# First token group of an attention + two-FFN kernel: q re-tiled into its own place, two PSUM bank sets, later rounding of g's last tile

## The edit

- q of group 0 is copied by tiles into four new places (`q_tiles`, in room of x_hi that is not yet used) and no longer over k, so the copy waits for q alone and not for the kv product. For the first pair q is loaded ahead of k and v. GpSimd makes all four pairs' copies first, ahead of all weights and rests.
- q of group 1 is loaded by tiles by the DMA itself (runs of 64 elements), so its copies on GpSimd and ScalarE go. Its loads are started only after the last q of group 0 is in.
- The transposes and products of alternate head pairs use alternate sets of three banks (0 to 2, 3 to 5); kv and q of pair h+1 stand before the wait for the norm of pair h. Nine matmuls on the identity matrix are put in at the start.
- In the first pair of the layer, the halves 3 and 6 are rounded and split in another order.
- GpSimd's sums for later segments are made in four pieces of 128x288.
- In the first layer, `g_round` and `g_rest` of g's last tile move from the end of pair pp to behind `part(u, 0)` (ScalarE) and behind two flushes (VectorE) of pair pp+1.

```diff
@@ -72,10 +72,15 @@
-    FIRST_ROUNDS = ((0, 0), (7, 0), (0, 1), (7, 1), (3, 0), (3, 1), (6, 0), (6, 1), (5,), (1,), (2,), (4,))
-    POOL_RESTS = (((0, 0), (7, 0), (0, 1), (7, 1), (5, 0), (5, 1)), (3, 6))
-    DVE_RESTS = (((3, 0), (3, 1), (6, 0), (6, 1), (2, 0), (2, 1), (1, 0), (1, 1), (4, 0), (4, 1)),
+    FIRST_ROUNDS = ((0, 0), (7, 0), (0, 1), (7, 1), (3, 0), (6, 0), (3, 1), (6, 1), (5,), (1,), (2,), (4,))
+    POOL_RESTS = (((0, 0), (0, 1), (7, 0), (7, 1), (5, 0), (5, 1)), (3, 6))
+    DVE_RESTS = (((3, 0), (6, 0), (3, 1), (6, 1), (2, 0), (2, 1), (1, 0), (1, 1), (4, 0), (4, 1)),
                  (0, 1, 2, 4, 5))
+    PIECES = [(c, slice(s * PART, (s + 1) * PART)) for c in range(2) for s in range(2)]
+    WARM = 9
@@ -98,7 +103,10 @@
         eps_col = sb("eps_col", [P, 4], F32)
+        xhi_at = spot[0]
         x_hi = sb("x_hi", [P, STEPS, 2, SEQ], F32R)
+        q_tiles = [sb(f"q_tiles{h}", [P, 2 * SEQ], F32, xhi_at + n * 2 * SEQ * 4) for h, n in enumerate((1, 2, 5, 3))]
         xlo_at = spot[0]
@@ -269,6 +277,19 @@
+        def head_by_tiles(h, bb, odd):
+            dst = kvq[0][bb * HALF:(bb + 1) * HALF, 2, :].rearrange("p (t h d) -> p t h d", h=2, d=HD)[:, :, odd, :]
+            return dst, q[2 + bb, 2 * h + odd].rearrange("(p t) d -> p t d", t=ROWS)
+        def by_tiles(G, h, t):
+            return (kvq[0][:, 2, :] if G else q_tiles[h][:])[:, t * P:(t + 1) * P]
+        def load_order(h):
+            return (0, 1, 2) if h else (2, 0, 1)
@@ -307,6 +328,10 @@
+        def first_bank(h, j):
+            return JS * (h % 2) + j
@@ -390,24 +415,28 @@
-                buf, _ = staged(1, h)
...
                 sp.wait_ge(qT_mm, JS * (before + 1))
-                for which in range(3):
+                for which in range(2):
                     for bb in range(2):
-                        sp.dma_start(*heads(1, h, which, bb)).then_inc(q_in[buf] if which == 2 else kv_in[buf], 16)
+                        sp.dma_start(*heads(1, h, which, bb)).then_inc(kv_in[0], 16)
+                for bb in range(2):
+                    for odd in range(2):
+                        sp.dma_start(*head_by_tiles(h, bb, odd)).then_inc(q_in[0], 16)
             for h in range(PAIRS):
-                for which in range(3):
+                for which in load_order(h):
                     sp.dma_start(*heads(0, h, which, 0)).then_inc(q_in[h] if which == 2 else kv_in[h], 16)
...
+            sp.wait_ge(q_in[PAIRS - 1], 32)
             load_heads(0)
@@ -505,28 +534,22 @@
-                def turned(G, h):
+                for h in range(PAIRS):
                     for j in range(JS):
-                        by_tiles(G, h, j)
-                turned(0, 0)
-                turned(0, 1)
-                turned(0, 2)
+                        turned(h, j)
                 b11, b12, b21, b22 = quarters(0)
...
                 half_rest(0, 0)
+                half_rest(0, 1)
+                split(1, PLAIN_SLOT[1], b12)
                 half_rest(7, 0)
-                turned(0, 3)
-                split(1, PLAIN_SLOT[1], b12)
+                half_rest(7, 1)
                 split(2, PLAIN_SLOT[2], b21)
-                half_rest(0, 1)
-                half_rest(7, 1)
                 split(3, PLAIN_SLOT[3], b22)
...
                 half_sum(2, 0)
-                turned(1, 0)
                 half_rest(5, 0)
@@ -551,13 +574,11 @@
-            def by_tiles(G, h, j):
-                buf, fill = staged(G, h)
-                pool.wait_ge(kv_mm, PAIRS * G + h + 1)
-                pool.wait_ge(q_in[buf], 32 * fill)
-                dst = kvq[buf][:, 0, :].rearrange("p (t h d) -> p t h d", h=2, d=HD)[:, 3 * j:3 * j + 3]
-                src = kvq[buf][:, 2, :].rearrange("p (h t d) -> p t h d", h=2, d=HD)[:, 3 * j:3 * j + 3]
+            def turned(h, j):
+                pool.wait_ge(q_in[h], 32)
+                dst = q_tiles[h].rearrange("p (t h d) -> p t h d", h=2, d=HD)[:, 3 * j:3 * j + 3]
+                src = kvq[h][:, 2, :].rearrange("p (h t d) -> p t h d", h=2, d=HD)[:, 3 * j:3 * j + 3]
                 nc.gpsimd.tensor_copy(dst, src).then_inc(q_ready, 1)
@@ -567,15 +588,15 @@
                                  4: (s4, a12, s2, ALU.subtract), 5: (s3, a11, a21, ALU.subtract)}[n]
-                nc.gpsimd.tensor_tensor(dst, a, b, op).then_inc(side_sum, 1)
+                for c, part in PIECES:
+                    add = nc.gpsimd.tensor_tensor(dst[:, c, part], a[:, c, part], b[:, c, part], op)
+                add.then_inc(side_sum, 1)
...
                 pool.wait_ge(x_high, x_rounded(seg, n))
-                for c in range(2):
-                    for part in (slice(0, PART), slice(PART, SEQ)):
-                        op = nc.gpsimd.tensor_tensor(x_lo[:, n, c, part], operand(seg, n)[:, c, part],
-                                                     x_hi[:, n, c, part].bitcast(F32), ALU.subtract)
+                for c, part in PIECES:
+                    op = nc.gpsimd.tensor_tensor(x_lo[:, n, c, part], operand(seg, n)[:, c, part],
+                                                 x_hi[:, n, c, part].bitcast(F32), ALU.subtract)
                 op.then_inc(side_ready, 1)
@@ -649,12 +670,13 @@
                 i = UNITS * G + JS * h + j
-                buf, _ = staged(G, h)
-                pe.wait_ge(q_ready, i + 1)
+                if G:
+                    pe.wait_ge(q_in[0], 32 + 64 * (h + 1))
+                else:
+                    pe.wait_ge(q_ready, i + 1)
                 wait_turn(bank)
                 for n in range(3):
-                    t = 3 * j + n
-                    mm = pe.transpose(ps[:, bank, n * P:(n + 1) * P], kvq[buf][:, 0, t * P:(t + 1) * P], ident[:])
+                    mm = pe.transpose(ps[:, bank, n * P:(n + 1) * P], by_tiles(G, h, 3 * j + n), ident[:])
                 mm.then_inc(qT_mm, 1)
@@ -872,22 +894,21 @@
             pe.wait_ge(consts, 3)
+            for _ in range(WARM):
+                pe.matmul(ps[:, BANK_D, 0:P], ident[:], ident[:], start=True, stop=True)
+            for j in range(JS):
+                q_turn(0, 0, j, first_bank(0, j))
             kv(0, 0)
-            for j in range(JS):
-                q_turn(0, 0, j, j)
             for h in range(PAIRS):
...
                     if h:
-                        o_turn(0, h - 1, j, j)
-                    q_kv(0, h, j, 3 + j)
-                    if h == 0 and j == 1:
-                        kv(0, 1)
+                        o_turn(0, h - 1, j, first_bank(h - 1, j))
+                    q_kv(0, h, j, first_bank(h, j))
                 if h + 1 < PAIRS:
+                    kv(0, h + 1)
                     for j in range(JS):
-                        q_turn(0, h + 1, j, j)
-                if h + 2 < PAIRS:
-                    kv(0, h + 2)
+                        q_turn(0, h + 1, j, first_bank(h + 1, j))
@@ -908,15 +929,6 @@
         def _(act):
-            def by_tiles(G, h, j):
-                buf, fill = staged(G, h)
-                act.wait_ge(kv_mm, PAIRS * G + h + 1)
-                act.wait_ge(q_in[buf], 32 * fill)
-                dst = kvq[buf][:, 0, :].rearrange("p (t h d) -> p t h d", h=2, d=HD)[:, 3 * j:3 * j + 3]
-                src = kvq[buf][:, 2, :].rearrange("p (h t d) -> p t h d", h=2, d=HD)[:, 3 * j:3 * j + 3]
-                nc.scalar.copy(dst, src).then_inc(q_ready, 1)
@@ -971,10 +983,7 @@
                 if not evict:
-                    if a == 0 and h:
-                        for j in range(JS):
-                            by_tiles(1, h, j)
-                    elif a == 7:
+                    if a == 7:
                         root(1, h)
@@ -1061,9 +1070,8 @@
                 half_round(3, 1)
+                half_round(6, 1)
                 attend(0, True)
-                half_round(6, 0)
-                half_round(6, 1)
                 first_round(5)
@@ -1109,6 +1117,8 @@
                 part(u, 0)
+                if pp > 2:
+                    g_round(pp - 1, 3)
                 attend(at, False)
@@ -1138,7 +1148,8 @@
                 sigmoid(pp, 3)
-                g_round(pp, 3)
+                if SEGS[seg_of(pp + 1)][1] == 2:
+                    g_round(pp, 3)
@@ -1174,21 +1185,20 @@
                     if h:
-                        keep(0, h - 1, j, j)
-                    square(0, h, j, 3 + j)
-                    if h == 0 and j == 1:
-                        kv_keep(0, 1)
-                if h == 3:
+                        keep(0, h - 1, j, first_bank(h - 1, j))
+                    square(0, h, j, first_bank(h, j))
+                if h + 1 == PAIRS:
                     half_round(3, 0)
                 root(0, h)
-                if h + 2 < PAIRS:
-                    kv_keep(0, h + 2)
+                if h + 1 < PAIRS:
+                    kv_keep(0, h + 1)
                 if h in (1, 2):
...
             nc.scalar.activation(eps_col[:, 2:3], eps_col[:, 1:2], ACT.Sigmoid)
+            half_round(6, 0)
             for j, bank in enumerate((2, 6, 7)):
```

(22 more changed lines are left out.)

## What the kernel has to compute

```python
# q, k, v: (4, 8, 576, 64)   g_norm: (64,)
kv = einsum('bhsd,bhse->bhde', k, v)
o = einsum('bhsd,bhde->bhse', q, kv)
o = o / sqrt(mean(o * o, -1) + 1e-6) * g_norm
x = o.transpose(0, 2, 1, 3).reshape(2304, 512)
h = x @ w_in                      # 512 x 2048
x = (h * sigmoid(h)) @ w_out      # 2048 x 512
y = ((x @ w_a) * (x @ w_b)) @ w_out2   # 512 x 1536, 512 x 1536, 1536 x 512
```

## Where the time went without the edit

| what | before |
|---|---|
| device time, median of 3 (range) | 918.05 us (916.03 to 919.42) |
| profiled execution: its time, its span | 916.05 us, 914.3 us |
| TensorE matmul busy | 870.5 us (95%) |
| VectorE / ScalarE / GpSimd busy | 524.7 / 285.2 / 621.9 us |
| TensorE busy, 0 to 130 us | 108.1 of 130 us |
| TensorE busy, 130 to 490 us | 345.7 of 360 us |
| mean granted TensorE clock | 0.993 of full speed |

### Its profile

How to read it: one execution, slowest core, us unless ns; L and a number is a source line. 1 busy time by engine, 2 the same in 40 slices (tenths; PEclk the granted TensorE clock), 3 DMA queues, 4 the chain that set the end, 5 groups by cost and what they waited for, 6 DMA issues and landing times.

```text
span 914.3 us, 16965 instructions
## 1 busy us (share of the span) xinstructions
PE 870.5 (95%) x6564; PEld 822.1 (90%) x6564; DVE 524.7 (57%) x816; ACT 285.2 (31%) x479; POOL 621.9 (68%) x887
## 2 busy tenths in 40 slices
PE   4989999999999999999999999999999999999998
PEld 3679889999999999999989999999998999999996
DVE  2576566647886655556683553553565544535535
ACT  2765344444443222223342211211242211211210
POOL 1696436554587767655688877977979877767760
PEclk9999999999999999999999999999999999999999
DMA  9741312310011111111011110210210151111103
GB/s 265 181 111 52 87 40 73 97 47 25 31 40 47 47 48 47 27 43 44 28 47 39 56 47 24 70 47 24 67 50 23 48 150 46 47 47 47 47 24 104
DMA packets 38784, 55.63 MB, mean 61 GB/s; under 512 B 2609, under 2 KB 23089, under 8 KB 38705
## 3 DMA queue, kind: packets, MB, share of 16 engines
q1 hardware_dynamic: 35984, 49.55, 19.1%
q10 hardware_dynamic: 2720, 4.98, 1.9%
HBM read 49.81 MB, written 4.72 MB: 60 GB/s over the span
## 4 chain that ended last, share of the span: by engine, by line
PE 83%; DVE 8%; POOL 2%; issue 2%; ACT 2%; DMA 2%; SPq 1%; ACTq 0%; POOLq 0%; DVEq 0%
PE ps L712 43%; PE ps L776 7%; PE ps L777 6%; PE ps L778 6%; PE ps L798 5%; PE ps L800 5%; PE ps L799 5%; DVE g_lo L1348 2%; DMA kvq<-in_v_dram 2%; PE ps L669 2%; DVE ps L1326 1%; PE ps L679 1%; DVE xy L1362 1%; PE ps L644 1%; PE ps L728 1%
## 5 line engine op out<-in xcount | busy, mean ns | idle before, releaser
L712 PE MATMUL ps<-x_hi,w_hi 128*128 128x288 f32 x1092 | 237.9, 300 | 14.9 <-ACT kept L1029 11.1
L712 PE MATMUL ps<-x_lo,w_hi 128*128 128x288 f32 x1092 | 234.8, 297 | 0.0
L712 PE MATMUL ps<-x_hi,w_lo 128*128 128x288 f32 x1092 | 233.7, 296 | 0.0
L712 PEld LDWEIGHTS ps<-x_hi,w_hi 128*128 128x128 f32 x1092 | 179.3, 189 | 29.2 <-POOL w_lo L449 15.6
L712 PEld LDWEIGHTS ps<-x_hi,w_lo 128*128 128x128 f32 x1092 | 176.9, 190 | 0.0
L712 PEld LDWEIGHTS ps<-x_lo,w_hi 128*128 128x128 f32 x1092 | 175.3, 189 | 0.0
L447 POOL TENSOR_SCALAR w_hi<-wt 128x256 fp32r<-128x256 f32 x156 | 70.2, 450 | 150.3 <-PE ps L712 145.9
L776 PE MATMUL ps<-g_hi,d_hi 128*128 128x288 f32 x512 | 155.1, 303 | 4.5 <-DVE g_lo L1348 2.3
L777 PE MATMUL ps<-g_lo,d_hi 128*128 128x288 f32 x512 | 151.8, 296 | 0.0
L778 PE MATMUL ps<-g_hi,d_lo 128*128 128x288 f32 x512 | 151.7, 296 | 0.0
L1029 ACT COPY kept<-ps 128x576 f32<-128x576 f32 x117 | 75.2, 643 | 244.4 <-PE ps L712 243.8
(11 more groups left out here) (101 smaller groups left out, 1208.6 us busy)
## 6 DMA issues: line engine op xcount, KB each, us to landing
raw<-in_moe_w_out_dram SPq DMA_DIRECT2D x28, 512.0 KB, 3.8
raw<-in_moe_w_in_dram SPq DMA_DIRECT2D x15, 512.0 KB, 3.6
raw<-in_moe_w_a_dram SPq DMA_DIRECT2D x12, 512.0 KB, 3.6
raw<-in_moe_w_b_dram SPq DMA_DIRECT2D x12, 512.0 KB, 3.6
kvq<-in_k_dram SPq DMA_DIRECT2D x12, 288.0 KB, 5.7
kvq<-in_v_dram SPq DMA_DIRECT2D x12, 288.0 KB, 7.2
kvq<-in_q_dram SPq DMA_DIRECT2D x12, 288.0 KB, 9.6
out_dram<-xy SPq DMA_DIRECT2D x27, 128.0 KB, 2.4
```

Of the source, the lines that this page charges most:

```text
L712: mm = pe.matmul(ps[:, bank + s, 0:PART], w, x[:, n, c, s * PART:(s + 1) * PART], start=(begins and first), stop=last, skip_group_check=no ...
```

## A guess before measuring

The prediction took TensorE to bound the kernel, with only its idle time to win; 5 us (first group), 8 us (first layer) and 0.5 us (smaller effects) made 13.5 us, 918.05 - 13.5 = 904.5 us, range 898 to 911 us.

## Timing with the edit

The edit saved 2.3% of the run time.

The changed kernel took 896.34 us (median of four; 895.0 to 897.5) against 917.04 us for the kernel before: ratio 0.977 (95% interval 0.974 to 0.980). Measured once more beside three other kernels it took 898.31 against 917.51 us, ratio 0.979 (0.977 to 0.981). So it is faster by some 20 us, where 13.5 us were forecast.

The account below looks back on a forecast made before the run.

Parts of the forecast that it names:

- TensorE bounds the kernel, and only its idle time can be won: Whole kernel: TensorE is busy for 870.5 of 914.3 us, so a gain can come only from its idle time.
- 8 of the 10.2 us of waits for the partial sum come back: First layer, 250 to 490 us: TensorE waits 10.2 us for the partial sum in `kept`; 8 us were expected back.
- ScalarE rounds g's last tile ahead of that copy: First layer: ScalarE's list has this rounding before the `kept` copy; putting it behind was to bring 8 us.
- the small term: Smaller effects, namely the pieces on GpSimd and the nine matmuls at the start: 0.5 us together.
- 5 us from the first group: First group, last head pair: q's copy no longer waits on GpSimd, last norm 6 to 7 us earlier, 5 us reaching the end.
- The serial part: First group, each pair: product, square, sum, root, inverse and norm stay serial, 5.4 us from third pair's norm to fourth's.
- GpSimd's saved copies: First group, 40 to 60 us: GpSimd loses 1.41 us (last pair) and 1.93 us of copies ahead of its rests.
- The way to the other side: Group 1's q loads and late g tile's readers: 5 us lost at each, time 919 us; within 0.5% 0.06, slower 0.02.
- Nine products at the start: Kernel start: nine matmuls on the identity, counted within the 0.5 us of smaller effects.

## Review

### Why the prediction was right in direction and wrong in size

The forecast was 904.5 us: 13.5 us less than before, 5 us of it from the first group of heads, 8 us from the partial sums in the first layer and 0.5 us from the rest. Measured were 896.34 us against 917.04, so 20.7 us less, and 19.2 us less when both were measured again. The names below: `g` is the activated tile, `g_round` ScalarE's rounded copy of it, `g_rest` VectorE's difference of the two (into `g_lo`), `held` a place in SBUF for a tile, and `kept` ScalarE's copy of a partial sum out of PSUM, which TensorE's next step waits for.

The main cause of the measured outcome is the first layer. With only the two edits there (GpSimd's sums in four pieces; g's last tile rounded behind the next pair's first partial sum) the kernel took 898.49 us against 917.59: 19.1 us, the whole change within its scatter. Two steps failed: the gain in the layer, put at 8 us, was about 18 to 19, and that of the first group, put at 5 us, was 0 to 1.4. With only the rest of the change it took 916.17 against 917.59 us, and 917.77 against 917.51 on a second measurement.

- **TensorE bounds the kernel, and only its idle time can be won:** right for most of it. In the stretch from the first partial sum at 77 us to the same product early in the second layer (418.80 us long before, 400.67 after) its idle time fell from 18.5 to 6.1 us. Its busy time fell too, from 400.35 to 394.58 us, which the step left out. Windows of the kernel before (from and to, length, busy us and instructions of TensorE, its weight loads, VectorE, ScalarE and GpSimd, then the granted clock, the DMA engines' share and GB/s):

```profile
375.00:376.00 1.00, 1.00 (x7) 1.00 (x7) 0.17 (x1) 0.00 (x0) 0.00 (x0) 0.63 0.00 0
376.00:378.00 2.00, 2.00 (x10) 2.00 (x9) 0.00 (x0) 0.64 (x1) 0.95 (x2) 0.50 0.00 0
378.00:379.00 1.00, 1.00 (x7) 1.00 (x6) 0.46 (x1) 0.00 (x0) 0.87 (x2) 0.66 0.00 0
```

  The granted clock is at half (1.2 GHz) for 3.4 us from 375.3 us, just after a stall of 1.81 us that ended at 374.3, and once more for 3.4 us from 402.6 us, after a stall that ended at 401.9. TensorE has work all through both and does half of it, an estimate of 2 x 3.4 / 2 = 3.4 us lost; by the periods of the products it is 1.5 us each. In the kernel after neither these stalls nor these dips are there.
- **8 of the 10.2 us of waits for the partial sum come back:** right by name, and the failing step by size, since it took one name of wait for the whole. These waits fell from 11.1 to 2.4 us, by 8.7. The layer gave 18.1 us in the profiles. The rest is idle time under other names (12.4 - 8.7 = 3.7 us; VectorE's `held` 1.3 us and one of its `g_lo` waits of 1.8 us are gone) and the 5.8 us less busy time, 3.4 us of it by the estimate for the two dips. The other 2.4 us of busy time I can't assign. Set product by product, the 18.1 us fall in three parts: 10.2 us in the five products where a whole GpSimd sum lay over `g_rest` (2.0 to 2.1 us each), 3.0 us behind the two dips, and 4.9 us in small parts of up to 1.6 us, mostly in other products. The pieces alone give the second part and 9.1 us of the first, the later tile alone gives all three.
- **"ScalarE rounds g's last tile ahead of that copy":** right, and the second half of the cause was not seen. That tile was late because VectorE's rest of the tile ahead of it took 2.57 us in place of 0.75, held by GpSimd's whole sum of 2.68 us. The pieces, put at a part of 0.5 us, are worth 13.7 us alone (903.87 against 917.59 us), the later tile 18.7 us alone (898.92), both 19.1 us: two cuts through one chain, either of which takes most of it. Added to the later tile the pieces give 0.4 us, so the small term stands and the 8 us for the later tile are what was mis-sized.
- **5 us from the first group:** wrong; 0 to 1.4 us. The step, that the last pair's norm comes 6 to 7 us earlier once its q no longer waits for GpSimd, and that 5 us of this reach the end, failed in three places. First, kv and q of the next pair filled the wait for the norm in the kernel before already. Its timeline on TensorE between the second pair's last product and the turn of its first norm:

```profile
28.33 0.88 PE L669 MATMUL ps<-kv_sb,qT_sb 128*64 128x128 f32 x12
29.14 1.20 PE L657 MATMUL ps<-ident,kvq 128*128 128x128 f32 x9
30.27 1.28 PE L644 MATMUL ps<-kvq 64*64 64x64 f32 x72
31.62 0.55 PE L679 MATMUL ps<-ident,o_sb 128*128 128x128 f32 x3
```

  Behind the first pair only the last one waited for its q, 0.99 us, and the last norm came 1.0 us earlier after the change (43.22 for 44.22 us). The serial part was also misread: 38.82 us is the third pair's second tile, its first norm started at 37.88 us, so from that norm to the fourth's it was 6.3 us and not 5.4. In the kernel after it was 7.1 us, with VectorE's copy of the next pair's q (0.5 us) now ahead of the norm. With the norm ahead of that copy, TensorE kept busy through the start and the old order of rests, the last norm started at 38.80 and 40.94 us in two executions. Second, GpSimd's saved copies (1.41 + 1.93 us) went into a new wait of 3.57 us. GpSimd forms the rests of halves of x, (0, 0) being the first half of operand 0. The change put the rest of (0, 1) ahead of that of (7, 0), and (0, 1) is rounded only behind the third pair's root in ScalarE's list. With that order alone put back the kernel took 893.26 against 898.31 us beside it, and 894.05 against 896.34 us when the two were not measured beside each other. Third, with GpSimd at work all through 44 to 57 us VectorE's sums and rests took up to 1.98 us each in place of 0.75; its six behind the last norm took 11.7 us together, against 8.6 in the kernel before.
- **The way to the other side** (q in runs of 256 bytes and later, a stall moved to the late tile's readers): did not come. Packets under 512 bytes rose from 2609 to 11952, and no wait of TensorE for group 1's q or for the late tile beyond 0.9 us shows in the trace after.
- **Nine products at the start:** nothing; without them the kernel took 895.43 us, with them 896.34.

### What to carry to other kernels

When the fast engine waits, follow the wait back through every engine's list until an operation is longer than its kin, and ask what the others did just then: here the name on the stall was a ScalarE copy, the delay was made by a GpSimd sum lying over a VectorE operation, and either a shorter sum or a better place in the list removed most of it. Price such a chain over the whole layer, by the length of each product's period before and after, and not by one name of wait: here the name gave 8.7 us, and waits under other names and the clock behind the stalls made it 18.1. And when an engine's list is reordered along with a saving, compare where its next critical item starts: a saving can be given back there in one wait.

### What the runs showed of the hardware that was not expected

- VectorE operations with both inputs in SBUF took 0.75 us (128x576) with GpSimd idle, up to 1.9 to 2.0 us beside its work of the same size, and 2.57 us when started 0.72 us into a GpSimd operation of 2.68 us. With one input in PSUM they stayed at 0.76 us or less in 85 of 85 cases. Cut in four, the same GpSimd sum took 3.68 us in place of 2.68, but the longest `g_rest` from SBUF fell to 1.30 us.
- TensorE's granted clock fell to half for 3.4 us right after stalls of only 1.8 to 1.9 us. All three profiles of kernels with the four stalls for `kept` in the first layer have two such falls between 347 and 408 us; the eleven profiles of kernels without these stalls have none between 65 and 670 us. It doesn't follow every stall: two of the four stalls have none behind them, and the same wait of 1.9 us for weights at the start of the second layer of group 1 stands in all fourteen profiles of this study, with a fall behind it (between 671 and 701 us) in seven. Here the kernels that stalled less also lost less to the clock, 3.0 us of the 18.1 in the first layer.
- Nine matmuls on the identity from 1.6 to 5.8 us did not make the products behind them fast: TensorE then waited 1.1 us for q and 2.9 us for v, and the first 36 products took 4.11 us, against 2.19 when further products filled these waits. The granted clock reads 1.00 in that stretch of both profiles, so by this row alone the slow start can't be seen.
